# Reading TensorE's moving rows from the last column to the first

### What is the reference?

```python
scores = np.matmul(z, z.transpose(0, 2, 1)) / 3136      # z: 4 x 3136 x 64
attn = np.maximum(scores, 0.0) ** 2
x = u * np.matmul(attn, v)                              # u, v: 4 x 3136 x 256
h = np.maximum(x @ w_in, 0.0)                           # w_in: 256 x 1024
conv = sum(conv_w[k] * shift(h, k - 1) for k in range(3))   # along the sequence
out = (h / (1.0 + np.exp(-conv))) @ w_out               # w_out: 1024 x 256
```

### What was edited?

Views with a column step of -1 are given to TensorE as moving operands of the scores (L426, L459, L464, L467), of the attention's product (L482, L510) and of the up projection (L540). The scores therefore lie in their bank, and then in attn, with the query columns mirrored; the attention's product reads them backward, so that its bank holds the queries in order again. The up projection reads x backward and writes its bank backward as well, so h is in order. The down projection (L566), the last block's own up projection (L586) and all other engines' instructions stay as they were.

```diff
+        def backward(row):
+
+            return row[:, ::-1]
...
-                        done = mm(scores_bank(n, p)[:, e, 0:WIDTHS[n]], w[rows, at:at + P], z_mv[rows, n % 2, z, 0:WIDTHS[n]],
+                        done = mm(scores_bank(n, p)[:, e, 0:WIDTHS[n]], w[rows, at:at + P], backward(z_mv[rows, n % 2, z, 0:WIDTHS[n]]),
...
-                                      a[rows, 2 * slot(n, p) + e, 0:WIDTHS[n]],
+                                      backward(a[rows, 2 * slot(n, p) + e, 0:WIDTHS[n]]),
...
-                            done = mm(pair_bank(m, F)[:, e, 0:WIDTHS[m]], w[rows, at:at + P], x[rows, c, 0:WIDTHS[m]],
+                            done = mm(backward(pair_bank(m, F)[:, e, 0:WIDTHS[m]]), w[rows, at:at + P],
+                                      backward(x[rows, c, 0:WIDTHS[m]]),
```

More of the change, by code:

```diff
@@ L447, in first_scores @@
                     for e, rows in enumerate((UPPER, LOWER)):
-                        done = mm(ps_s[:, e, cols], w[rows, 0:P], z_mv[rows, 0, z, cols], start=k == 0, stop=k == 2)
+                        done = mm(ps_s[:, e, cols], w[rows, 0:P], backward(z_mv[rows, 0, z, cols]), start=k == 0, stop=k == 2)
                         if k == 2:
@@ L458, in high @@
                 def high():
-                    mm(ps_s[:, 0, cols], z_hi[one, tile], z_mv[one, n % 2, 0, cols], start=True, stop=True
+                    mm(ps_s[:, 0, cols], z_hi[one, tile], backward(z_mv[one, n % 2, 0, cols]), start=True, stop=True
                        ).then_inc(last_high_ready, 1)
@@ L463, in last_scores @@
                     high()
-                mm(ps_s[:, 1, cols], z_hi[two, tile], z_mv[two, n % 2, 1, cols], start=True, stop=False)
+                mm(ps_s[:, 1, cols], z_hi[two, tile], backward(z_mv[two, n % 2, 1, cols]), start=True, stop=False)
                 if one == LOWER:
                     high()
-                mm(ps_s[:, 1, cols], z_lo[two, tile], z_mv[two, n % 2, 0, cols], start=False, stop=True
+                mm(ps_s[:, 1, cols], z_lo[two, tile], backward(z_mv[two, n % 2, 0, cols]), start=False, stop=True
                    ).then_inc(scores_ready, 1)
@@ L482, in attend_first @@
                             done = mm(av_bank(0)[:, c, cols], v[rows, e * MODEL + c * P:e * MODEL + (c + 1) * P],
-                                      a[rows, e, cols], start=e == 0 and k == 0, stop=False)
+                                      backward(a[rows, e, cols]), start=e == 0 and k == 0, stop=False)
                             if e == 1 and k == 2:
```

### Where does the old version spend its time?

One profiled execution on the slowest core, in us unless ns is written; L12 is line 12 of the kernel. 1 busy time (PEld: TensorE's weight loads), 2 busy tenths in 40 slices (PEclk: granted clock), 3 DMA queues, 4 the chain that ended last, 5 costly groups with the idle time before them and its releaser, 6 DMA issues.

```text
span 1584.6 us, 37693 instructions
## 1 busy us (share of the span) xinstructions
PE 1579.9 (100%) x15584; PEld 1559.3 (98%) x15584; DVE 1392.3 (88%) x1959; ACT 1167.4 (74%) x2009; POOL 4.5 (0%) x14
## 2 busy tenths in 40 slices
PE   9999999999999999999999999999999999999999
PEld 8999999999999999999999999999999999999998
DVE  8898888899988888889998888888999888888888
ACT  8777767778776767678776777777877667777777
POOL 0000000000000000000000000000000000000000
PEclk9999999999999999999999999999999999999999
DMA  4100000112000000011210000001210000000000
GB/s 155 46 19 31 13 19 31 53 45 65 20 27 19 31 13 19 30 53 46 66 34 13 19 30 13 19 31 54 64 52 22 12 32 14 19 32 14 17 20 31
DMA packets 29770, 53.16 MB, mean 34 GB/s; under 512 B 2720, under 2 KB 19744, under 8 KB 29600
## 3 DMA queue, kind: packets, MB, share of 16 engines
q1 hardware_dynamic: 29600, 50.76, 9.8%
HBM read 37.89 MB, written 12.85 MB: 32 GB/s over the span
## 4 chain that ended last, share of the span: by engine, by line
PE 99%; DMA 0%; DVE 0%; SPq 0%; ACT 0%; issue 0%
PE ps_av L510 50%; PE ps_h L540 16%; PE ps_y L566 16%; PE ps_s L426 12%; PE ps_y L510 2%; PE ps_y L609 1%; PE ps_s L609 0%; PE ps_y L540 0%; DMA raw<-first_all 0%; PE ps_s L467 0%; PE ps_h L426 0%; PE ps_s L459 0%; PE ps_h L586 0%; PE ps_s L464 0%; PE ps_av L426 0%; PE ps_y L482 0%
## 5 line engine op out<-in xcount | busy, mean ns | idle before, releaser
L697 ACT ACTIVATE attn<-ps_s 128x448 f32<-128x448 f32 (+2 forms) x650 | 318.3, 542 | 374.3 <-PE ps_s L426 371.1
L908 DVE SCALAR_TENSOR_TENSOR attn<-ps_s,attn 128x448 f32<-128x448 f32 (+2 forms) x650 | 374.7, 618 | 120.0 <-ACT attn L697 118.4
L510 PE MATMUL ps_av<-attn_hi,v_lo 64*128 64x448 f32 (+2 forms) x2646 | 440.3, 359 | 0.0
L510 PE MATMUL ps_av<-attn_hi,v_hi 64*128 64x448 f32 (+2 forms) x2646 | 440.1, 359 | 0.1
L510 PE MATMUL ps_av<-attn_lo,v_hi 64*128 64x448 f32 (+2 forms) x2646 | 439.7, 359 | 0.0
L929 DVE TENSOR_TENSOR attn_lo<-attn,attn_hi 128x896 fp32r<-128x896 f32 (+3 forms) x363 | 382.4, 1053 | 55.8 <-ACT attn_hi L706 32.2
L706 ACT ACTIVATE attn_hi<-attn 128x896 fp32r<-128x896 f32 (+3 forms) x363 | 336.0, 926 | 0.9 <-DVE attn L908 0.9
L510 PEld LDWEIGHTS ps_av<-attn_hi,v_hi 64*128 64x128 f32 x2646 | 318.7, 184 | 2.5 <-PE ps_av L510 0.3
L510 PEld LDWEIGHTS ps_av<-attn_lo,v_hi 64*128 64x128 f32 x2646 | 318.8, 184 | 2.3 <-DVE attn_lo L929 0.4
L510 PEld LDWEIGHTS ps_av<-attn_hi,v_lo 64*128 64x128 f32 x2646 | 318.8, 184 | 1.9
L426 PE MATMUL ps_s<-z_mv,z_hi 64*128 64x448 f32 (+2 forms) x1296 | 277.0, 359 | 0.0
(11 more groups left out here) (137 smaller groups left out, 1889.8 us busy)
## 6 DMA issues: line engine op xcount, KB each, us to landing
u_sb<-u_win SPq DMA_DIRECT2D x24, 448.0 KB, 3.8
out<-y_sb SPq DMA_DIRECT2D x21, 448.0 KB, 2.9
raw<-v_all SPq DMA_DIRECT2D x36, 256.0 KB, 2.8
raw<-first_all SPq DMA_DIRECT2D x23, 256.0 KB, 2.7
z_raw<-z_win SPq DMA_DIRECT2D x23, 224.0 KB, 3.8
raw<-z_all SPq DMA_DIRECT2D x9, 256.0 KB, 3.4
u_sb<-u_win SPq DMA_DIRECT2D x3, 512.0 KB, 4.1
out<-y_sb SPq DMA_DIRECT2D x3, 512.0 KB, 2.6
```

The source lines that it names most:

```text
L510: done = mm(av_bank(n)[:, c, 0:WIDTHS[n]], v[rows, j * MODEL + c * P:j * MODEL + (c + 1) * P], a[rows, 2 * slot(n, p) + e, 0:WIDTHS[n]], s ...
L697: act.activation(attn[:, slot(n, p), e, 0:WIDTHS[n]], scores_bank(n, p)[:, e, 0:WIDTHS[n]], ACT.Relu, scale=1.0 / SEQ / SEQ).then_inc(relu ...
L908: dve.scalar_tensor_tensor(a, scores_bank(n, p)[:, e, 0:WIDTHS[n]], 0.0, a, ALU.max, ALU.mult).then_inc(attn_ready, 1)
```

### How long did it take before?

| what | value |
|---|---|
| time, median of 2 runs | 1586.35 us (1586.21 to 1586.49) |
| span of the profiled execution | 1584.6 us |
| TensorE matmul busy | 1579.9 us (100%), 15584 matmuls |
| VectorE busy | 1392.3 us (88%) |
| ScalarE busy | 1167.4 us (74%) |
| mean granted TensorE clock | 1.000 |

### What was predicted before the run?

TensorE alone was taken to bound the kernel: an unchanged 200 ns step keeps 1586 us, while losing half or all the excess over 6,400 pairs gives 1544 or 1501 us. It predicted 1582 us, range 1505 to 1640 us.

### Did it help?

Run time went up by 2.4%.

The changed kernel takes 1624.36 us (two runs, 1624.31 and 1624.41) against 1586.35 us: a ratio of 1.024, with an interval of 1.0218 to 1.0262. It is 38.0 us slower. Lines have moved by 4 or 5: L426 is now L430, L510 is L514, L540 is L544, L566 is L571.

The account below looks back on a forecast made before the run.

Parts of the forecast that it names:

- forecast of no change: Whole kernel: time stays at 1586 us as the likeliest outcome, point forecast 1582 us; chance of within 2% 0.43.
- TensorE alone sets the end: Whole kernel: TensorE is busy 1579.9 of 1584.6 us, holds 99% of the last chain, and nothing inside it waits.
- the sum is its step times its pairs: Reversed lines: no instruction added or removed, so the time hangs on the step of a pair over 6,400 pairs.
- about 6,400 pairs: L426, L510 and L540: about 12,800 of 15,584 matmuls get a reversed reading order.
- the two matmuls of a pair to start together: TensorE's timeline: two 64-row matmuls start together, and the next two follow exactly 200 ns later.
- a pair's step stays at 200 ns: Reversed matmuls: a pair keeps its 200 ns, so the kernel stays at 1586 us; held likeliest.
- a reversed row covers the same addresses: Reversed rows: same addresses as before, and no costlier column order for VectorE or ScalarE; no extra time.
- a saving of up to 13 ns as the alternative: Reversed pairs: losing half or all the excess saves 42 or 85 us; chance of over 2% faster 0.32.
- the excess of a pair: 448-column pairs: about 13 ns above 186.7 ns, ascribed to streaming four-byte columns, not to waiting for another engine.
- the strongest way to a slower kernel: L540's 1,270 pairs: backward write at half rate, 200 ns more each, about 1840 us; over 2% slower 0.25.
- Half rate for the reads: All backward reads: if all ran at half rate, the kernel would end at about 2870 us.

### Why the forecast of no change was wrong

**What slowed the kernel.** TensorE's 64-row matmuls come in pairs, one on the upper and one on the lower 64 partitions. With the moving row read from the last column to the first, the step from one pair of 448 columns to the next grows by 6.4 ns: from 200.3 to 206.7 ns in the attention. TensorE is busy all the time, and 5580 such pairs, 698 of 512 columns (4.2 ns more) and 184 of 256 (2 ns more) add up to about 39 us, where 38.0 us were measured. What counts is the order inside 64 columns. When the rows were swept downward in stretches of 64 that rise inside, the kernel took 1586.10 us, as before the change (1586.35); when the stretches rose and the 64 columns inside were read downward, it took 1624.24 us, as after it (1624.36). That is the main cause, shown from both sides. Attention rows in falling stretches of 16 columns that rise inside took 206.8 ns, in a run in which the untouched down projection rose to 201.9 ns.

**Right: TensorE alone sets the end, and the sum is its step times its pairs.** The changed kernel's TensorE is busy 1618.1 of 1622.5 us, and the step and the counts give the measured difference. The forecast's count of about 6,400 pairs is 6,462 in the trace. It took the two matmuls of a pair to start together; they start 35 to 38 ns apart in the stretch it read, which doesn't change the step of 200 ns.

**Wrong: that a pair's step stays at 200 ns, because a reversed row covers the same addresses.** This is the step that failed, and it was an assumption: in the trace of before every row was read forward, so no line there could show what another order costs. The forecast put 0 ns there, with a saving of up to 13 ns as the alternative, and so came to 1582 us, just below the 1586.35 us of before; it was 6.4 ns of cost. Its range, up to 1640 us, holds the 1624.36 us, but no term of its sum leads to a time between 1586 and 1840 us: that the range covers it is luck.

**Half shown: that the excess of a pair belongs to how four-byte columns are streamed.** The forecast took what a step of 200 ns has above 448 columns at one a cycle (186.7 ns at the 2.4 GHz level) to belong to the columns, and not to a wait for another engine. The second half holds: at 448 columns the excess rose on the reversed lines only (the down projection kept 200.0 ns), and the attention's step is 206.6 ns with VectorE and ScalarE idle and 206.7 ns with both busy. The first half is only argued: no run reads columns of another size, and the excess does not grow in step with the columns. Over the three reversed lines it is 13.6 ns before and 20.0 ns after for 448 columns, 16.0 and 20.0 ns for 512, and 11.8 and 13.8 ns for 256. That there was an excess was no reason to expect that another order would reduce it.

**Wrong: the strongest way to a slower kernel.** The forecast named the backward write of the up projection's bank, at half rate, with 1840 us. With x read forward and only the bank written backward, its step was 200.0 ns: the write costs nothing. In the changed kernel, too, the attention, which writes forward, and the up projection, which writes backward, share one step (206.7 and 206.6 ns). Half rate for the reads (2870 us) was far too much; the possibility between nothing and half rate was left out.

**Place is not the cause, though it matters.** The rows had been laid at element 16 of a 256-byte line. With all of them at 48, so that a backward read starts at the mirror image of where a forward one did, the kernel took 1626.13 us. With z, the attention and x at 0, 48 and 32 (one run each), forward reading took 1605.34 us and backward 1617.81 us: the price of the order is 12.5 us there instead of 38.0, because forward reading has itself lost 19 us. So 38 us is the price in this layout, in which forward reading is at its fastest of those tried.

**What a page says of it.** The Trainium skill, on its page SBUF — State Buffer, in the section "Door 1: The DMA port swizzle", says that SBUF has lines of 16 bytes, that consecutive accesses within one line, at least two of them, run at full bandwidth, and that each access that crosses to a new line pays. A plain reversal keeps each 16-byte line's four columns together and crosses lines as often as forward reading, and so do stretches of 16 columns. By that rule both would keep the forward step of 200.3 ns; the traces have 206.7 and 206.8 ns. So the rule doesn't tell the price of TensorE's moving reads here, and the measurement decides.

**Open.** What makes stretches of 16 columns too short and of 64 long enough, and on which side 32 falls, is not settled, nor why the price is 6.4 ns for 448 columns, 4.2 for 512 and 2 for 256. Whether the moving reads meet the weight loads, which always read forward, was not tried.

### What carries over to other kernels?

In a kernel bound by TensorE with four-byte columns, mirror a row on the side of the bank (a backward write cost nothing here) rather than by a negative step through a moving row (3.2% a pair at 448 columns, 1.8% at 512). Where only whole stretches of 64 columns have to change places, and the columns inside may stay in order, the moving read can do it: that cost nothing here. Before forecasting that another access order is neutral, ask whether any row of the trace shows that order; if none does, the range has to hold a small cost as well as a small gain. A line left as it was (here the down projection) is the control that tells the cost of an operand from that of its surroundings.

### What did the runs show of the hardware?

- The order of a moving row's columns sets the pace of fp32r matmuls at a mean granted clock of 1.000: 200.3 ns a pair forward, 206.7 backward (448 columns), 229.1 and 233.3 (512). Falling stretches of 64 columns that rise inside run at the forward pace (200.3 ns), falling stretches of 16 take 206.8 ns, of which a part may be their surroundings' (the untouched down projection rose to 201.9).
- A reversed pair takes 20.0 ns more than its columns at one a cycle of 2.4 GHz, at 448 and at 512 columns alike; a forward pair takes 13.6 and 16.0 ns more.
- A reversed pair of the attention takes the same time with VectorE and ScalarE idle (206.6 ns) and busy (206.7 ns).
- The step of a reversed pair is steadier than that of a forward one: 204 to 207 ns from the 5th to the 95th percentile in the attention, against 197 to 202.
- The places of the moving rows in their 256-byte lines shift the pace, too: with all rows at 48, the down projection, read forward, took 202.7 ns instead of 200.0. It also rose to 201.4 where its own rows stood still and the other operands had moved (forward reading, 1605.34 us), so the row's own place and that of the rows beside it are not told apart.
- A bank written from the last column to the first takes no longer (200.0 ns a pair in the up projection).
